# Bank use and slot positions at three stage ends of an attention, expert mixture and channel mix kernel

## The diff under test

It does four things. (1) In the last attention step the two transposes that widen the reciprocal sums stand in slots 4 and 5, not in 2 and 3. (2) In the last expert step the eight output products use four banks (the two score banks, then also the two `turned` banks), and each waits for the product four slots before, not two. (3) The third receptance tile of a half has a bank of its own, that of key groups 3 and 7, and waits for the ReLU of group 7; key group 3 of the next half waits for the exponential of that tile. (4) Of the four shares of the first blend that are made within the expert stage, the first two are begun in slots 3 and 4 of step LAST - 1 (before: 6 and 7) and split in slots 6 and 7 (before: 7 and 8).

```diff
             def spread_at(p):
-                return () if p < 1 else (2, 3) if p == PAIRS else (2,)
+                return () if p < 1 else (4, 5) if p == PAIRS else (2,)
...
-            NOW_AT = {(LAST - 1, NT): 0, (LAST - 1, NT + 1): 1, (LAST, 1): 2, (LAST, 2): 3}
-            BLEND_AT = {(g, s + 1): c for (g, s), c in NOW_AT.items()}
+            NOW_AT = {(LAST - 1, 3): 0, (LAST - 1, 4): 1, (LAST, 1): 2, (LAST, 2): 3}
+            BLEND_AT = {(LAST - 1, NT): 0, (LAST - 1, NT + 1): 1, (LAST, 2): 2, (LAST, 3): 3}
...
+            def spare_bank(g, s):
+                n = s - store_at(LAST)[1] - 1
+                return turned[n % 4 - 2][:, :] if g == LAST and n % 4 >= 2 else score[s % 2][:, 1, :]
...
             def last_spare(g, s):
+                if g == LAST and s - store_at(LAST)[1] - 1 >= 2:
+                    return (g, spares_of(g)[s - 4]) if s - 4 in spares_of(g) else None
...
-            r_bank = [turned[0], turned[1]]
+            r_bank = [turned[0][:, 0:DM], turned[1][:, 0:DM], score[1][:, 1, 0:DM]]
...
                         if f >= 4:
                             pe.wait_ge(relu_done, d_k(p, f - 4, i))
+                        elif p > 0 and f == 3:
+                            pe.wait_ge(sig_exp, d_t(p - 1, OT - 1, i))
...
                     for t in range(OT):
-                        g = p * OT + t
-                        if g >= 2:
-                            pe.wait_ge(sig_exp, d_t(*divmod(g - 2, OT), i))
+                        if t == OT - 1:
+                            pe.wait_ge(relu_done, d_k(p, FC - 1, i))
+                        elif p > 0:
+                            pe.wait_ge(sig_exp, d_t(p - 1, t, i))
```

More of the change, by code:

```diff
@@ L1195, in fill_spare @@
                 def fill_spare(g, s, c):
-                    bank = score[s % 2][:, 1, :]
+                    bank = spare_bank(g, s)
                     if last_spare(g, s):
@@ L1303, in act_part @@
                             act.copy(xT[:, (g // 2 - 1) * DC + m, 1 + a * HALF:1 + (a + 1) * HALF],
-                                     score[s % 2][:, 1, 0:HALF]).then_inc(out_kept_act, 1)
+                                     spare_bank(g, s)[:, 0:HALF]).then_inc(out_kept_act, 1)
                         if (g, s) in WO_AT:
@@ L1435, in dve_part @@
                             dve.tensor_copy(xT[:, (b - 1) * DC + m, 1 + a * HALF:1 + (a + 1) * HALF],
-                                            score[s % 2][:, 1, 0:HALF]).then_inc(out_kept, 1)
+                                            spare_bank(g, s)[:, 0:HALF]).then_inc(out_kept, 1)
                         for n in LOT_AT.get((g, s), []):
@@ L1460, in channel_mix @@
             res = sb("res", [P, OT, DM], F32)
-            r_bank = [turned[0], turned[1]]
+            r_bank = [turned[0][:, 0:DM], turned[1][:, 0:DM], score[1][:, 1, 0:DM]]
+            assert OT == 3
             v_bank = [side, mixed]
@@ L1594, in step @@
                     for t in range(OT):
-                        g = p * OT + t
-                        if g >= 2:
-                            pe.wait_ge(sig_exp, d_t(*divmod(g - 2, OT), i))
+                        if t == OT - 1:
+                            pe.wait_ge(relu_done, d_k(p, FC - 1, i))
+                        elif p > 0:
+                            pe.wait_ge(sig_exp, d_t(p - 1, t, i))
                         w = slice(t * P, (t + 1) * P)
-                        product(r_bank[g % 2][:, 0:DM],
+                        product(r_bank[t],
                                 [(m_h[m][1][:, c, w], m_l[m][1][:, c, w], wr_h[:, c, :], wr_l[c])
@@ L1652, in step @@
                             act.wait_ge(res_free[what], i * 32 + 16 * (1 + p))
-                            act.activation(res[:, what, :], r_bank[(p * OT + what) % 2][:, 0:DM], ACT.Exp,
+                            act.activation(res[:, what, :], r_bank[what], ACT.Exp,
                                            scale=-1.0).then_inc(sig_exp, 1)
```

## The program it belongs to

```python
attn_out = _attn_ref(q, k, v, proj)          # attention, masked to equal hash buckets
x = np.ascontiguousarray(attn_out.transpose(0, 2, 1, 3)).reshape(B, S, H * D)
x = _moe_ref(x=x, **moe_kwargs)              # top 2 of 4 experts, each a causal attention head with wo
return _moe2_ref(x=x, **moe2_kwargs)         # xk, xr: blends of x with the token before
# _moe2_ref:
#   k = np.maximum(xk @ w_k, 0.0); v = k * k @ w_v
#   r = 1.0 / (1.0 + np.exp(-(xr @ w_r))); return r * v
```

## Baseline

| what | value |
|---|---|
| time, median of 3 runs | 555.26 us (555.08 to 556.2) |
| the profiled execution's own time | 555.84 us |
| its span | 554.0 us |
| PE busy | 535.5 us (97%), granted clock 0.997 |
| DVE busy | 386.3 us (70%) |
| ACT busy | 337.7 us (61%) |
| POOL busy | 19.5 us (4%) |
| DVE reciprocal of a receptance tile (L1710) | 12 times, 3354 ns each |

### Profiler output for the unedited kernel

The page is one execution under the profiler, slowest core; times in us unless marked ns, Lnnn a source line. Parts: engine busy times, 40 slices in busy tenths (PEclk is TensorE's granted clock), DMA queues, the critical chain, the costliest instruction groups (busy, mean ns, idle before and its releaser), DMA issues.

```text
span 554.0 us, 9685 instructions
## 1 busy us (share of the span) xinstructions
PE 535.5 (97%) x3270; PEld 428.6 (77%) x3270; DVE 386.3 (70%) x809; ACT 337.7 (61%) x730; POOL 19.5 (4%) x36
## 2 busy tenths in 40 slices
PE   7889999999999999999999999989999999999997
PEld 6677767677777777588877988758978978988986
DVE  2787777777777777643656458667899993992581
ACT  2787778777777777835676555666755740830410
POOL 2000000000000000110040101010100000000000
PEclk8999999999999999999999999999999999999999
DMA  6665546555555544124222421105221001001001
GB/s 171 175 148 140 146 124 155 140 142 141 142 141 142 141 115 142 39 62 92 58 57 58 122 66 26 37 6 163 63 76 38 20 1 58 1 1 57 1 0 58
DMA packets 28026, 47.97 MB, mean 87 GB/s; under 512 B 4612, under 2 KB 14168, under 8 KB 27864
## 3 DMA queue, kind: packets, MB, share of 16 engines
q1 hardware_dynamic: 27592, 46.74, 32.0%
q10 hardware_dynamic: 400, 0.79, 0.6%
HBM read 20.72 MB, written 4.76 MB: 46 GB/s over the span
## 4 chain that ended last, share of the span: by engine, by line
PE 72%; DVE 12%; ACT 7%; issue 4%; DMA 3%; SPq 1%; POOL 0%; DVEq 0%; ACTq 0%
PE mixed L577 11%; PE turned L557 9%; PE score L544 7%; PE score L1566 6%; PE score L545 5%; PE score L1082 5%; PE mixed L1566 5%; PE side L1566 4%; PE turned L1566 4%; PE mixed L1082 3%; PE mixed L1189 2%; PE turned L1164 2%; DVE sq L1696 2%; DVE sq_l L1702 2%; PE side L1082 2%
## 5 line engine op out<-in xcount | busy, mean ns | idle before, releaser
L731 DVE TENSOR_REDUCE smin<-score 128x1 f32<-128x768 f32 x96 | 91.8, 956 | 35.0 <-PE score L545 31.7
L642 ACT ACTIVATE prob<-score,sbias,ssc 128x768 f32<-128x768 f32 x96 | 95.3, 993 | 13.2 <-DVE sbias L734 10.6
L656 ACT COPY probT<-turned 128x384 f32<-128x384 f32 x144 | 63.7, 477 | 37.1 <-PE turned L557 37.0
L557 PE MATMUL turned<-ident,prob 128*128 128x128 f32 x576 | 78.7, 272 | 0.7 <-ACT probT L656 0.6
L544 PE MATMUL score<-arena 128*128 128x384 f32 x192 | 74.4, 387 | 3.5 <-ACT prob L642 3.2
L557 PEld LDWEIGHTS turned<-ident,prob 128*128 128x128 f32 x576 | 68.3, 140 | 5.5 <-issue 1.7
L577 PE MATMUL mixed<-probT,v_nat 128*64 128x384 f32 x360 | 68.0, 499 | 0.0
L545 PE MATMUL score<-arena 128*128 128x384 f32 x192 | 64.8, 338 | 0.0
L544 PEld LDWEIGHTS score<-arena 128*128 128x128 f32 x192 | 36.0, 188 | 34.9 <-issue 28.2
L1288 ACT ACTIVATE e_prob<-score,e_smin 128x128 f32<-128x128 f32 (+5 forms) x48 | 30.5, 636 | 23.6 <-DVE e_smin L1392 23.2
L1710 DVE RECIPROCAL res<-res 128x512 f32<-128x512 f32 x12 | 40.2, 3354 | 0.4
(11 more groups left out here) (171 smaller groups left out, 1043.7 us busy)
## 6 DMA issues: line engine op xcount, KB each, us to landing
arena<-arena SPq DMA_DIRECT2D x45, 192.0 KB, 3.3
arena<-early SPq DMA_DIRECT2D x32, 192.0 KB, 3.4
early<-early SPq DMA_DIRECT2D x32, 192.0 KB, 3.0
qk<-in_qT_dram SPq DMA_DIRECT2D x16, 192.0 KB, 3.5
v_nat<-in_v_dram SPq DMA_DIRECT2D x8, 384.0 KB, 3.2
out_dram<-res SPq DMA_DIRECT2D x12, 256.0 KB, 2.0
qk<-in_kT_dram SPq DMA_DIRECT2D x15, 192.0 KB, 3.7
rinv_b<-rinv_rows_d SPq DMA_DIRECT2D x28, 96.0 KB, 2.7
```

The source lines that it names most:

```text
L557: ins = pe.transpose(turned[half][:, j * P:(j + 1) * P], prob[s % 2][:, half, j * P:(j + 1) * P], ident[:, :])
L642: act.activation(prob[s % 2][:, :, :], score[s % 2][:, :, 0:HALF], ACT.Exp, bias=sbias[:, s % 2, :], scale=ssc[:, s % 2, :], accum_out=ssu ...
L656: act.copy(*turned_copy(p, s, half)).then_inc(probT_act, 1)
L731: dve.tensor_reduce(smin[:, b, :], score[b][:, :, 0:HALF], AX.XY, ALU.min).then_inc(min_ready, 1)
```

## Timing with the edit

The kernel needs nearly the same time, 0.2% more.

The changed kernel takes 556.93 us (median of 19 runs, 556.05 to 559.22) against 556.15 us before in the same comparison (median of 19 runs, 555.08 to 556.66). The ratio is 1.002, with a 95% interval of 1.0013 to 1.0028: the change costs about 0.2%, or 0.8 us by the medians. The profiled execution of the changed kernel took 556.19 us, with a span of 554.4 us (before 554.0 us) and a mean granted clock of 1.000 (before 0.997). It lies near the quick end of its runs, so the traces tell where about 0.4 us of the difference come from; what slower runs add is taken up at the end.

What follows compares the result with a forecast made beforehand. The prediction took TensorE, busy for 97% of the span, as the bound, so only its waits move the time: 555.26 - 2.1 + 0.3 + 0.3 + 2.5 = 556.3 us, range 553.8 to 557.8.

Steps and rivals of the forecast that it cites:

- the move of the two blend shares: Slots 3 and 4 of the step before the last: TensorE loses 3.0 us, regains some 0.5 us; 2.5 us more.
- strongest way to the other side: VectorE and ScalarE absorb earlier shares in idle time, casts end before TensorE needs the sums: 553.0 us; faster by over 0.2%: 0.22.
- The steps of that loss: Slots 3 and 4: VectorE's part follows ScalarE's share, slot 4's minimum comes 1.0 us later, the copy at 353.02 about 3.2 us later.
- The widened sums: Last attention step: GpSimd wait of 0.47 us goes, ScalarE's four casts make TensorE wait some 0.75 us; net 0.3 us more.
- The banks: Output products and receptance tiles: waits of 0.6 + 0.6 us for copies and 0.9 us for exponentials go, 2.1 us less.
- the estimate of 0.3 us given back: First two halves: TensorE runs further ahead of VectorE, busy with 3.35 us reciprocals; a later wait gives 0.3 us back.

## Looking back

### Why the prediction was right

**The main cause of the slower time is the move of the two blend shares** from slots 6 and 7 to slots 3 and 4 of the step before the last of the expert stage. With the shares alone put back, the kernel took 554.02 us instead of 556.93 us; with the shares alone moved in the kernel before, it took 559.54 us against 555.97 us. The prediction had 2.5 us for this move, and the profiled executions before and after show 2.3 us. The medians have more, 2.7 us (1.95 under and 0.8 us over the kernel before) and 3.6 us; of the second, 1.56 us came from a lower clock of TensorE in the execution that was profiled. The mechanism that the prediction named is that VectorE stands in program order behind ScalarE's part of a share and everything behind it comes late. It is shown by the kernel in which only VectorE's part of the shares came one slot later: the two idle times of 1.35 and 1.46 us were gone, with the same work in the same stretch, and it took 553.99 us. The prediction's strongest way to the other side, that the engines absorb the earlier shares in idle time, is answered by these idle times: VectorE stood still for them instead.

**The steps of that loss** came as predicted too. VectorE's copy of a turned tile of exponentials, for which TensorE's next transposes wait, was to come 3.2 us later; it came 3.4 us later (356.39 against 353.02 us), 0.2 us of it brought along from the widened sums. TensorE was to lose 3.0 us and regain 0.5 us; it lost 3.0 us and regained 0.7 us. One wait was not seen ahead: the scores of slot 5 go into a score buffer that held slot 3's output product, and waited 1.02 us for VectorE's copy of it. It lies on the way to the same late point and added nothing to the sum: VectorE took the minimum of these scores only at 355.52 us, about 2 us after they were there.

**The widened sums**, whose two transposes moved from slots 2 and 3 to 4 and 5 of the last attention step, were predicted to cost 0.3 us through a wait of 0.75 us for ScalarE in place of 0.47 us for GpSimd. The wait was 0.66 us and TensorE came 0.2 us later. With the shares put back, putting the sums back as well did not move the time (554.14 against 554.02 us): TensorE's later wait for the low part of w_v was 1.03 us long instead of 0.85 us and took it up. The step was right where it happens and too large at the end.

**The banks**, four for the output products and one of its own for the third receptance tile, were sized wrong twice, and the errors cancel by luck. The prediction took away the listed waits, 1.2 us for the output products and 0.9 us for the receptance tiles. Where they stood, the first gave 2.0 us, and the second, changed alone, 1.4 us, for three and two waits: each wait of TensorE cost 0.2 to 0.3 us more than its listed length. One of them in the kernel before:

```profile
381.59 0.34 PE L1082 MATMUL score<-y_l,wo_h 128*128 128x384 f32 x1
382.55 0.44 PE L1082 MATMUL score<-y_h,wo_h 128*128 128x384 f32 x1 [0.62 <-ACT xT L1303]
382.83 0.33 PE L1082 MATMUL score<-y_h,wo_l 128*128 128x384 f32 x1
```

These matmuls otherwise start 0.17 us apart, so the 1.24 us from the first to the third hold 0.9 us of loss, where the list has 0.62 us. Against that the estimate of 0.3 us given back, for which the prediction gave no working, was too small: between the first two w_v tiles alone 1.0 us went back, in a wait for VectorE's low part of w_v, which comes only after the first reciprocal of 3.35 us:

```profile
409.73 3.35 DVE L1721 RECIPROCAL res<-res 128x512 f32<-128x512 f32 x1
413.00 2.43 DVE L1684 TENSOR_TENSOR wv_l<-mlp_raw,wv_h 128x512 fp32r<-128x512 f32 x4
413.68 0.50 PE L1574 MATMUL side<-wv_h,sq_h 128*128 128x512 f32 x1 [0.70 <-DVE wv_l L1684]
```

This is the timeline of the changed kernel, VectorE and then TensorE's matmul with the fifth chunk of w_v. By its trace both banks together, less what went back, gave 2.2 us: TensorE was 2.54 us behind its place in the kernel before ahead of the output products, and 0.36 us at the third half. With the banks alone changed the kernel gained 1.8 us (554.14 against 555.97 us). The prediction had 1.8 us, from a gain and a loss that were each over 1 us too small (2.0 + 1.4 us gained, some 1.6 us given back).

**The whole**: predicted 1.0 us above the median that stood at 555.26 us, or 556.3 us. The trace shows 0.4 us and the medians 0.8 us; as a ratio the forecast was 1.002, which is what was measured. The absolute time is higher because the kernel before, with more runs, has a median of 556.15 us. That the ratio agrees to the last digit is partly luck, since the terms of the banks and of the widened sums were off and made up for each other. The other 0.4 us of the medians are not explained. TensorE's clock was not in the prediction. With the shares moved alone, TensorE was busy for only 3.56 us of the 6 us around the two new waits, its granted clock then fell to 0.63 over 4 us, and 1.56 us were lost besides the waits. The profiled execution of the changed kernel kept the full clock in that place. Of its nine runs of 557 us and more, five had a mean granted clock of 1.000 over the span, so no such drop made these long; the other four had 0.993 to 0.996, and a mean does not tell where in the span the clock was low. What makes the changed kernel's longer runs stays open.

### What to carry to other kernels

When an operation is moved to an earlier slot, ask what the engine behind it will stand idle for: a pair of operations on two engines, put in the same slot, makes the second engine wait with everything that it has queued, and one slot between the two can cost nothing (553.99 us) where the same slot costs 2.3 us or more (556.93 us). Count a wait of TensorE by when the next matmul would have started, which here was 0.2 to 0.3 us more than its listed length. A wait removed ahead of a stage that another engine paces only makes the next wait longer (with the output products' four banks alone 2.0 us were gained there, and at the end 0.9 us were left in the trace and 0.3 us by the medians, 555.57 against 555.9 us), so look for the wait inside the paced stretch first.

### What was not expected of the hardware

In one execution, of the kernel before with the shares alone moved, TensorE's granted clock fell behind two waits of 1.0 and 1.2 us (0.63 over the next 4 us; matmuls of 384 columns 0.52 instead of 0.34 us), while an execution of the changed kernel with the same two waits kept the full clock. Here two waits were followed by a further loss of 1.56 us, in one execution and not in the other. That the waits brought the drop is argued from its place right behind them, and not shown.
